# Values of an attention head in two blocks of three key tiles instead of three blocks of two

### Which function is being tuned?

```python
q_assign = argmax(einsum('bhsd,hcd->bhsc', q_n, c_n)); k_assign = argmax(einsum('bhsd,hcd->bhsc', k_n, c_n))
scores = where(q_assign == k_assign, q @ k.T / sqrt(64), -1e9)
attn = exp(scores - max(scores)); attn = attn / (sum(attn) + 1e-9)
x = attn @ v                                   # then (1536, 512)
x = x / sqrt(mean(x * x) + 1e-6) * rms_g       # MLP 1
x = (silu(x @ w_gate) * (x @ w_val)) @ w_out
g = s * relu(x @ w_in) ** 2 + b                # MLP 2
return g @ w_out2
```

### What was edited?

In each head the values go in two blocks: key tiles 0 to 2 in slot 3, with the denominators of the head before ahead of them and the turned row of maxima behind them, and key tiles 3 to 5 in slot 0 of the next head. The cluster products move from slot 5 of even heads to slot 0 of odd heads, ahead of the values there. Maxima 0 and 1 of head h + 2 are computed side by side in slot 5, between the two halves of the scores. ScalarE's roundings and its copy of the row of maxima (`copy_m`) move to other slots, and the normalisation of the first group's tokens (`widen_rr`, `normalise`, `round_x`) moves into the last head.

```diff
--- before.py
+++ after.py
@@ -765,9 +765,13 @@
                     if odd and kt == 1:
                         sign_of_max(G)
                     if even:
-                        for n in {0: (0,), 1: (1, 2), 2: (3,), 3: (4,), 5: (5,)}.get(kt, ()):
+                        for n in {0: (0, 1, 2), 3: (3, 4)}.get(kt, ()):
                             round_heads(G, n)
-                    if kt == 4 and live(h + 1):
+                    if h % 2 and 1 <= (h + 1) // 2 < NPAIR and kt == 0:
+                        round_heads((h + 1) // 2, 5)
+                    if h == 14 and kt == 3:
+                        root(0)
+                    if kt == 3 and live(h + 1):
                         copy_m(h + 1)
                     if odd and kt == 5:
                         one_hot(G)
@@ -775,11 +779,9 @@
                         square(0, kt - 3)
                         if kt == 5:
                             square(0, 3)
-                    if h == 14 and kt == 3:
-                        root(0)
-                    if h == 15 and kt < 2:
-                        round_x(0, 2 * kt)
-                        round_x(0, 2 * kt + 1)
+                    if h == 15 and kt in (2, 3):
+                        round_x(0, 2 * kt - 4)
+                        round_x(0, 2 * kt - 3)
                     if h == BH - 1 and kt in (1, 3):
                         round_wi(0, kt // 2, kt // 2, IN1)
                     if h == BH - 1 and kt == 5:
@@ -1197,6 +1199,10 @@
                 GR = (h + 2) // 2
                 rows = h % 2 == 0 and 1 <= GR < NPAIR
                 if h == BH - 1:
+                    dve.wait_ge(rr_wide, 1)
+                    dve.wait_ge(par_in, 3 * DMA)
+                    for c in range(DT):
+                        normalise(0, c, psum[:, 7, :])
                     add_last(1)
                     rest_of_wi(0, 0, 0, IN1)
                     add_last(2)
@@ -1207,21 +1213,16 @@
                         turn_rows(GR)
                     if odd and GO > 1 and w == 4:
                         cluster_max(GO)
-                    if h == 14 and w == 10:
-                        mean_squares(0, psum[:, 7, G_TOK - 4:G_TOK])
                 if live(h + 1):
                     join_max(h + 1)
+                if h == 14:
+                    mean_squares(0, psum[:, 7, G_TOK - 4:G_TOK])
                 if odd:
                     first_max(GO)
-                if h == 14:
-                    reciprocal_rms(0)
                 if live(h - 1):
                     finish(h - 1)
                 if h == 14:
-                    dve.wait_ge(rr_wide, 1)
-                    dve.wait_ge(par_in, 3 * DMA)
-                    for c in range(DT):
-                        normalise(0, c, psum[:, 7, :])
+                    reciprocal_rms(0)
                 if live(h + 2):
                     take_max(h + 2, 0)
                     take_max(h + 2, 1)
@@ -1710,16 +1711,10 @@
                         pe.wait_ge(still_set, 1)
                         for n in range(5):
                             keep_running(G_TOK)
-                    elif h % 2 == 0 and (h + 4) // 2 < NPAIR:
-                        cluster((h + 4) // 2)
-                    if h == -2:
+                    elif h == -2:
+                        cluster(1)
                         for n in range(17):
                             keep_running(G_TOK)
-                    if h == 14:
-                        pe.wait_ge(rden_set, 4 * 13 + 1)
-                        widen_rr(0, 7)
-                    if live(h + 2):
-                        maxima(h + 2, 0)
 
                 ahead = top and kt != 2 and (h, kt) != (0, 0)
                 if ahead:
@@ -1729,6 +1724,7 @@
                 if top:
                     maxima(h + 1, first + ahead)
                 if kt == 5 and live(h + 2):
+                    maxima(h + 2, 0)
                     maxima(h + 2, 1)
                 if live(h):
                     scores(h, kt, 1)
@@ -1736,23 +1732,29 @@
                     maxima(h + 1, first + ahead + 1)
                     if (h, kt) == (0, 0):
                         maxima(h + 1, first + 2)
-                if kt == 4 and live(h + 1):
-                    turn_m(h + 1)
+
                 if kt == 0 and live(h - 1):
-                    pv(h - 1, 4)
-                    pv(h - 1, 5)
-                if kt in (2, 4) and live(h):
-                    pv(h, kt - 2)
-                    pv(h, kt - 1)
-                if kt == 2 and live(h - 1):
-                    denominators(h - 1)
+                    if h % 2 and (h + 3) // 2 < NPAIR:
+                        cluster((h + 3) // 2)
+                    for j in range(3, KT):
+                        pv(h - 1, j)
+                    if h == BH - 1:
+                        pe.wait_ge(rden_set, 4 * 13 + 1)
+                        widen_rr(0, 7)
+                if kt == 3 and live(h):
+                    if live(h - 1):
+                        denominators(h - 1)
                     if h == 14:
                         sum_squares(0, 7, G_TOK - 4)
+                    for j in range(3):
+                        pv(h, j)
+                if kt == 3 and live(h + 1):
+                    turn_m(h + 1)
 
             for h in range(FIRST, BH):
                 for kt in range(KT):
                     slot(h, kt)
-            for kt in range(4, KT):
+            for kt in range(3, KT):
                 pv(BH - 1, kt)
 
             def multiply(n, m):
```

### Where does the old version spend its time?

The page is one execution under the profiler, slowest core; times in us unless marked ns, Lnnn a source line. Parts: engine busy times, 40 slices in busy tenths (PEclk is TensorE's granted clock), DMA queues, the critical chain, the costliest instruction groups (busy, mean ns, idle before and its releaser), DMA issues. The chain is left out here.

```text
span 775.5 us, 10947 instructions
## 1 busy us (share of the span) xinstructions
PE 757.7 (98%) x3677; PEld 584.7 (75%) x3677; DVE 587.0 (76%) x920; ACT 381.0 (49%) x626; POOL 206.0 (27%) x151
## 2 busy tenths in 40 slices
PE   6999999999999999999999999999999999999997
PEld 4666666666657888888878788888888878888875
DVE  5677777777677555567889999999878898787643
ACT  5666776677583222344344434333255453453543
POOL 4599999999971000100000000000000000000000
PEclk9999999999999999999999999999999999999999
DMA  4434534442405232133223212212133112201242
GB/s 154 117 97 119 125 90 131 121 108 68 145 11 175 89 103 86 56 112 104 81 82 131 75 54 82 63 60 82 41 85 120 54 55 70 81 31 51 82 149 96
DMA packets 35921, 70.48 MB, mean 91 GB/s; under 512 B 6120, under 2 KB 10216, under 8 KB 35872
## 3 DMA queue, kind: packets, MB, share of 16 engines
q1 hardware_dynamic: 35248, 69.05, 29.1%
q10 hardware_dynamic: 624, 0.82, 0.3%
HBM read 52.50 MB, written 3.15 MB: 72 GB/s over the span
## 5 line engine op out<-in xcount | busy, mean ns | idle before, releaser
L1059 DVE TENSOR_REDUCE m_half<-psum 128x1 f32<-128x384 f32 x192 | 104.6, 557 | 50.8 <-PE psum L1619 50.2
L581 POOL TENSOR_TENSOR arena<-arena 128x768 f32<-128x768 f32 x75 | 137.3, 1831 | 19.0 <-ACT arena L660 14.7
L660 ACT ACTIVATE arena<-psum 128x384 f32<-128x384 f32 x192 | 87.4, 485 | 57.6 <-PE psum L1596 55.2
L1619 PE MATMUL psum<-k,q 80*128 80x384 f32 x192 | 72.1, 376 | 2.5 <-DMA k<-k 1.8
L1629 PE MATMUL psum<-arena,vv 128*64 128x384 f32 x384 | 72.6, 499 | 0.0
L1593 PE MATMUL psum<-q,k 81*128 81x384 f32 x192 | 66.0, 344 | 0.3 <-DMA q<-q 0.3
L1596 PE MATMUL psum<-q,k 128*128 128x384 f32 x192 | 65.1, 339 | 0.1
L1619 PEld LDWEIGHTS psum<-k,q 80*128 80x128 f32 x192 | 35.9, 187 | 34.6 <-issue 22.9
L1346 DVE TENSOR_TENSOR spare<-spare,psum 128x512 f32<-128x512 f32 (+1 forms) x63 | 51.0, 810 | 10.4 <-PE psum L1792 9.4
L1285 DVE TENSOR_TENSOR k<-raw_all,q 128x512 fp32r<-128x512 f32 x56 | 38.5, 688 | 26.4 <-ACT q L835 26.1
L835 ACT ACTIVATE q<-raw_all 128x512 fp32r<-128x512 f32 x56 | 35.0, 626 | 37.2 <-PE psum L1817 17.9
(11 more groups left out here) (277 smaller groups left out, 1863.3 us busy)
## 6 DMA issues: line engine op xcount, KB each, us to landing
raw_all<-w_dram SPq DMA_DIRECT2D x120, 256.0 KB, 2.6
raw_all<-qk_dram SPq DMA_DIRECT2D x8, 768.0 KB, 4.8
raw_all<-w_dram SPq DMA_DIRECT2D x12, 512.0 KB, 3.7
spare<-w_dram SPq DMA_DIRECT2D x20, 256.0 KB, 2.9
vv<-v_dram SPq DMA_DIRECT2D x8, 384.0 KB, 3.4
q<-lo SPq DMA_DIRECT2D x8, 384.0 KB
x_t<-misc SPq DMA_DIRECT2D x32, 96.0 KB, 2.2
k<-lo SPq DMA_DIRECT2D x8, 378.0 KB
```

The source lines that it names most:

```text
L581: g.tensor_tensor(acc[h % 2][:], first[:], p_of(h, i)[:], ALU.add).then_inc(added, 1)
L660: s.activation(p_of(h, kt)[:, HALF * e:HALF * e + HALF], psum[:, n % NS, 0:HALF], ACT.Exp, scale=SCALE).then_inc(exped, 1)
L1059: d.tensor_reduce(m_half[:, w // 2, w % 2:w % 2 + 1], ps_max[w % NM], AX.X, ALU.max).then_inc(max_taken, 1)
L1619: t.matmul(ps_max[w % NM], q1[p][0:KM, i, P * j:P * j + P], k1[p][0:KM, i, HALF * f:HALF * f + HALF], start=True, stop=True).then_inc(max_ ...
```

### What were the times without the change?

| | before |
|---|---|
| median of 3 runs | 777.51 us (776.78 to 777.88) |
| the profiled execution | 777.14 us, span 775.5 us |
| granted TensorE clock over the span | 0.999 |
| TensorE busy (span) | 757.7 us (98%) |
| TensorE busy, 26 to 205 us (heads) | 176.65 of 179.00 us |
| VectorE busy there | 131.63 us |
| ScalarE busy there | 124.96 us |
| GpSimd busy there | 164.99 us |

### What did the forecast say?

TensorE was taken to set the pace in the sixteen heads. Waits 0.82 less 0.15 small waits less 0.39 saved switch gave +0.28 us a head, about +4 us over 15 heads: 781.5 us, 8 times in 10 within 774.5 to 787.

### Faster or slower?

The kernel now needs 1.6% more time.

The changed kernel takes 789.09 us (787.58 to 789.84, 4 runs) against 777.14 us (775.95 to 777.88, 4 runs): ratio 1.0162, interval 1.014 to 1.0184, slower by 12 to 13 us. Slower was forecast, but by 4 us: the time lies above the range of 774.5 to 787 us.

What follows compares the result with a forecast made beforehand.

Steps and rivals of the forecast that it cites:

- Slower was forecast: Whole kernel: about +4 us, chance 0.66 for slower, against 0.2 for faster and 0.14 for the same.
- Three blocks become two and save 0.39 us a head.: Each of sixteen heads: one switch less between fp32r matmuls and fp32 blocks, saving about 0.39 x 16 = 6 us.
- Maxima 9 and 10, and 0 and 1, become adjacent; VectorE needs 0.55 us each and has two banks; 0.36 us of wait each.: Each head: the matmul two further on needs 1.06 us, with 0.70 of work between; two 0.36 us waits.
- ScalarE's copy of the row adds 0.1.: Behind the block: ScalarE copies the turned row just as maximum 0 and the next scores want it; about 0.1 us more.
- Against that stand 0.15 us of small waits of today.: Each head: some 0.15 us of small waits in the kernel before, subtracted from the new waits.
- VectorE, ScalarE and GpSimd follow TensorE, so only TensorE's issue order counts: Sixteen attention heads: TensorE, busy almost without a gap, sets the pace; only changes to its issue order count.
- some tenths: Last head: the normalisation moved into its crowded VectorE time may cost some tenths of a us.

### Why the forecast had the side right and the size wrong

**The main cause.** The changed kernel has fewer blocks of values (fp32 matmuls, in groups of 0.64 us per key tile), and in these blocks VectorE and ScalarE caught up with TensorE. With two blocks a head instead of three, TensorE stands about 1.0 us a head in waits of 0.1 to 0.4 us and saves 0.44 us a head in entering and leaving blocks. Measured between the denominators of successive heads, a head takes 0.54 us more: 4.35 us over the first eight intervals, and about the same rate over the others, some 8 us over fifteen. The rest of the loss are three single places: two crowded heads (3.85 us, 2.8 above the usual rate), the last but one head (1.5 us, 1.0 above it), and the start (2.0 us, where the granted clock fell). In the profiled execution 2.0 us come back behind the heads.

**"Three blocks become two and save 0.39 us a head."** Right, slightly small. The changed trace leaves 0.40 and 0.33 us beyond the matmuls' own steps for its two blocks, where three of 0.39 stood: 0.44 saved. The Trainium skill, "TensorEngine Tiling (Array Packing)", section "Key Properties", says that changing the tiling mode drains TensorE. The trace agrees in so far as going from full scores to the values' half-width tiles and back costs 0.33 to 0.40 us a block; but the type changes there too, from fp32r to fp32, and no run separates the two. With the row of maxima turned between the denominators and the values, the block cost 0.30 more.

**"Maxima 9 and 10, and 0 and 1, become adjacent; VectorE needs 0.55 us each and has two banks; 0.36 us of wait each."** The mechanism is shown in a head without clusters. Waits of TensorE's weight loads for VectorE's maxima rose from 0.2 to 10.3 us. With each maximum taken over a third of the columns only, that head fell from 12.96 to 12.41 us, and the whole kernel from 789.09 to 782.10 us, while the kernel before fell only to 774.36. With scores put between maxima 9 and 10 again, and nothing else changed, the head gave back 0.34 us. The size: 0.39 at maximum 10, and at maximum 2 0.28 plus 0.11, because a matmul that waited is followed at 0.28 instead of 0.18 us. The least distance from one maximum to the one after next, forecast as 1.06 us, measured 1.0 to 1.06.

**"ScalarE's copy of the row adds 0.1."** It adds 0.23 us a head (0.15 ahead of maximum 0, 0.08 ahead of the next scores). Taking it away did not help by itself: with the row turned ahead of the values the stretch behind the block gained 0.22 and the block lost 0.30.

**"Against that stand 0.15 us of small waits of today."** The term that failed in a steady head, beside the copy's. The small waits are real: with short maxima the kernel before became 0.20 us shorter in a head without clusters. But the prediction credited them in full, though the change frees the two banks no sooner. With 1.0 for the waits, 0.44 for the blocks and no credit the sum is +0.56 us. Measured are 0.49 us in a head without clusters, so about half of the credit came at most, and 0.56 in one with them; the mean is 0.54. The forecast was +0.28. Over fifteen heads that is about 4 of the 7.6 us between the forecast (781.5) and the time.

**What the sum left out** is the other half of the miss. The step behind it is "VectorE, ScalarE and GpSimd follow TensorE, so only TensorE's issue order counts". ScalarE did not follow everywhere.
- Odd heads with clusters: a second wait lies beneath VectorE's. ScalarE takes a sign there between two slots of exponentials, for which it needs GpSimd's result. Before, a block of values came behind it. In the changed kernel VectorE's waits hide it, but when these were shortened it came out at the same size: the head moved from 13.75 to 13.76 us. With the sign moved later as well it fell to 13.12, and the head behind it, without clusters, rose by 0.84, from 12.41 to 13.25. The gap between the two kernels was 11.95 us and with short maxima in both 7.7 us: only about 4 us go with VectorE's time alone.
- Two crowded heads: squares and three roundings in a row held the exponentials, TensorE waited 1.18 us beyond its step, and the granted clock was 0.57 from 168 to 172 us. They took 29.72 us. With the roundings spread as before they took 27.42, while every head without clusters lost 0.58. In two variants that kept the roundings in a row, and whose clock stayed at 1.00 there, they took 27.90 and 28.05. So part of what the roundings seem to cost here is the clock, and these runs don't separate it cleanly.
- The last but one head: "some tenths" was forecast for the moved normalisation, on VectorE. What came was ScalarE's: its table for the exponentials is loaded behind the copy of the row, with the exponentials waiting, and no block covers it. In the kernel before, the same load (217.32 to 218.60) stood beside the values and the matmuls that spread the row factors, and TensorE shows no idle time behind it. The changed kernel's timeline, 226 to 233 us:

```profile
228.26 1.28 ACT L660 ACT_TABLE_LOAD   x1
229.55 2.52 ACT L660 ACTIVATE arena<-psum 128x384 f32<-128x384 f32 x6
230.09 0.44 PE L1594 MATMUL psum<-q,k 81*128 81x384 f32 x1 [1.59 <-ACT arena L660]
```

  That head took 14.86 us, against 13.36 before. With the row turned ahead of the values, so that the load runs beneath them, it took 13.23. With short maxima and no root to compute there (and with the sign moved, which touches no step of that head) it took 13.43, against 16.51 with short maxima alone; but the granted clock fell to 0.60 behind the wait in the latter, and so the load itself accounts for about 1.5 us of these 3.1. The Trainium skill, "ScalarE: Activation LUTs", section "What ACT_TABLE_LOAD costs", gives about 1.28 us for the load, which the trace shows, and about 1.38 us of drain beside it, which it does not: the copy ahead ended at 228.24, the load began at 228.26, and the exponentials followed at 229.55.

**Left open.** Why the clock falls near the start, while in the kernel before, with almost the same order up to there, it stays at 1.00, was not tried. What the fall costs can be read: denominators 0 began at 45.4 us before, at 45.7 and 45.9 in the two variants of the changed kernel whose clock stayed at 1.00 up to there (both with short maxima, which took 0.8 us off this stretch in the kernel before), at 47.4 in the changed kernel, and at 49.1 to 49.2 in the three other variants, where the clock was lower for longer (down to 0.50). The 2.0 us less behind the heads are no effect of the change: that stretch took 537.85 us before and 535.83 in the changed kernel, and 535.98 to 537.95 in the six other profiles, without order.

### What carries over to other kernels?

A block of long matmuls that need nothing new is not only a cost of switching: it is also the time in which the engines that free banks and make operands catch up. Before merging such blocks, lay out what the other engines do in each stretch between two blocks (here seven maxima of 0.55 us need 3.83 us, while the 19 matmuls between the two blocks, at 0.18 us each, take 3.4), and do it for every engine, since waits that overlap don't show until the longest is gone. Judge a removed wait by its own interval, not by the total: it may return in the next one. And look at the granted clock of that interval in both traces before giving the difference to the edit.

### What did the runs show of the hardware?

- The granted clock fell with TensorE never idle for long. In the changed kernel it was 0.53 and 0.62 in the 4 us windows from 28 to 36 us, and the window ahead (24 to 28 us) had TensorE busy for 3.20 of 4.00 us, with no single idle time over 0.47 us; at 168 to 172 us it was 0.57 behind an idle time of 1.02 us. Matmuls that step at 0.18 us at 2.4 GHz step at 0.32 there.
- The same idle time does not always bring the fall. Four profiles share one of 1.59 us in the last but one head: in three the clock was 0.57 to 0.60 over 4 us behind it, in one it stayed at 1.00. Of three with one of 1.02 to 1.07 us in the crowded heads it fell in one. Other stretches of the changed kernel, with 1.0 us of short waits a head, kept 1.00 throughout. The Trainium skill, "TensorE: Matmul & The Clock Gate", section "A second HAM failure mode: psum-queue depth-cycling", tells of a kernel in which frequent short idle times between groups of matmuls made the clock go back and forth. The falls here come behind short idle times too, but these traces don't show that they are the cause.
- In the last but one head the fall costs about as much as the wait in front of it: 16.3 to 16.5 us with it, 14.86 without.
- A matmul that waited 0.28 us or more is followed by the next at 0.28 instead of 0.18 us (146.08 and 146.37, 166.63 and 166.91): such a wait costs about 0.1 us beyond its length.
